# Attention's first unit dealt out anew among VectorE, ScalarE and GpSimd, with products of zeros on TensorE

## The edit

In unit 0 the high parts of k are copied head by head on ScalarE, not half by half; VectorE subtracts only head 0's low parts, and GpSimd head 1's (`second_low`), between its two chunks of q. The cluster rows are copied head by head on VectorE, and signalled one by one on both engines. GpSimd scales unit 1's q ahead of the zero fills. TensorE's wait at step 0 becomes three: step 0 waits for head 0's inputs and the first half of q, step 1 for head 1's, step 6 for q's second half. TensorE also multiplies zeros by zeros in 23 products of 128x128, into the bank that step 0's scores later overwrite.

```diff
@@ GpSimd
+            def scale(unit):
+                par = unit % 2
+                pool.wait_ge(raw_loaded[par][0], (unit // 2) * 16 + 16)
+                pool.wait_ge(cut_done, cuts(unit - 1))
+                g.tensor_scalar(qk_t[par][0], qk_t[par][0], SCALE, 0.0, ALU.mult, ALU.add).then_inc(q_scaled, 1)
+
+            def second_low(half):
+                cols = slice(half * HALF * P, (half + 1) * HALF * P)
+                pool.wait_ge(k0_high, 4 + 2 * half + 1)
+                g.tensor_tensor(k_clus[0][0:D, 1, cols], qk_t[0][1][D:P, cols], k_high[0][D:P, 1, cols].bitcast(F32), ALU.subtract).then_inc(k0_low_second, 1)
...
-            for chunk in range(2):
-                cut(0, chunk)
+            cut(0, 0)
+            for half in range(2):
+                second_low(half)
+            cut(0, 1)
+            scale(1)
             start(pool)
             for unit in range(1, s.UNITS):
                 for chunk in range(N_CUT):
@@ ScalarE
-            first_high(0)
+            first_high(0, 0)
             copy_close(0)
-            first_high(1)
+            first_high(0, 1)
             for half in range(2):
-                copy_rows(0, half)
+                first_high(1, half)
+            for half in range(2):
+                for h in range(2):
+                    first_rows(half, h)
@@ VectorE
             def first_low(half):
                 cols = slice(half * HALF * P, (half + 1) * HALF * P)
-                for h in range(2):
-                    own = slice(h * D, (h + 1) * D)
-                    dve.wait_ge(k0_high, 4 * half + 2 * h + 1)
-                    last = nc.vector.tensor_tensor(k_clus[0][0:D, h, cols], qk_t[0][1][own, cols], k_high[0][own, h, cols].bitcast(F32), ALU.subtract)
-                last.then_inc(k0_low, 1)
+                dve.wait_ge(k0_high, 2 * half + 1)
+                nc.vector.tensor_tensor(k_clus[0][0:D, 0, cols], qk_t[0][1][0:D, cols], k_high[0][0:D, 0, cols].bitcast(F32), ALU.subtract).then_inc(k0_low, 1)
+
+            def first_rows(h, half):
+                bank, cols = prep_bank(0, HOT[half]), slice(half * HALF * P, (half + 1) * HALF * P)
+                dve.wait_ge(prep_done, HOT[half] + 1)
+                nc.vector.tensor_scalar(k_clus[0][D:KR, h, cols], bank[(2 + h) * OHW:(3 + h) * OHW, 0:HALF * P],
+                                        PENALTY, -PENALTY, ALU.mult, ALU.add).then_inc(rows_dve, 1)
...
-            for half in range(2):
-                copy_rows(0, half)
+            for h in range(2):
+                for half in range(2):
+                    first_rows(h, half)
@@ TensorE
+            def keep_busy(count):
+                for _ in range(count):
+                    nc.tensor.matmul(psum[:, 0, 0:P], k["zeros"][:, 0:P], k["zeros"][:, 0:P], start=True, stop=True)
+
+            pe.wait_ge(const_done, 5)
+            keep_busy(3)
             pe.wait_ge(const_done, 8)
             pe.wait_ge(cent_link, 3)
             nc.tensor.transpose(prep[0:D, 0:P], cent_u[:, :], k["ident"][:, :]).then_inc(cent_turned, 1)
+            keep_busy(2)
             pe.wait_ge(cent_ready, 1)
...
             for slot in range(N_SLOT):
                 prepare(0, slot)
+                keep_busy((2, 11, 0, 5)[slot])
...
-                    if n == 0:
-                        pe.wait_ge(prep_act, (unit + 1) * N_ACT)
-                        pe.wait_ge(rows_dve, 2 * (unit + 1))
-                        pe.wait_ge(cut_done, cuts(unit))
-                        if unit == 0:
-                            pe.wait_ge(k0_high, 8)
-                            pe.wait_ge(k0_low, 2)
+                    if step == 0:
+                        pe.wait_ge(prep_act, 2)
+                        pe.wait_ge(rows_dve, 2)
+                        pe.wait_ge(cut_done, 1)
+                        pe.wait_ge(k0_high, 4)
+                        pe.wait_ge(k0_low, 2)
+                    elif step == 1:
+                        pe.wait_ge(prep_act, prepared_a(1))
+                        pe.wait_ge(rows_dve, prepared_b(1))
+                        pe.wait_ge(k0_high, 8)
+                        pe.wait_ge(k0_low_second, 2)
+                    elif step == UT // 2:
+                        pe.wait_ge(cut_done, cuts(0))
+                    elif n == 0:
+                        pe.wait_ge(prep_act, prepared_a(unit + 1))
+                        pe.wait_ge(rows_dve, prepared_b(unit + 1))
+                        pe.wait_ge(cut_done, cuts(unit))
```

More of the change, by code:

```diff
@@ L161, in cuts, with prepared_a, prepared_b @@
         return 2 + N_CUT * unit
+    def prepared_a(unit):
+        return unit * N_ACT + (2 if unit > 0 else 0)
+    def prepared_b(unit):
+        return 2 * unit + (2 if unit > 0 else 0)
     assert HALF == 3 and T == 6 and D == 64
@@ L237, in attention @@
         rows_dve = sem("rows_dve")
-        k0_high, k0_low = sem("k0_high"), sem("k0_low")
+        k0_high, k0_low, k0_low_second = sem("k0_high"), sem("k0_low"), sem("k0_low_second")
         q_scaled = sem("q_scaled")
@@ L286, in _ @@
                     sp.wait_ge(k0_low, 2)
+                    sp.wait_ge(k0_low_second, 2)
                 load_raw(unit)
@@ L301, in cut @@
                 cols = slice(half * HALF * P, (half + 1) * HALF * P)
[L302 to L305, removed]
+                if chunk == 0 and unit > 1:
+                    scale(unit)
                 if x == 0:
@@ L341, in copy_close, with first_rows @@
                 nc.scalar.activation(closeness[:, :], prep[:, 0:HALF * P], ACT.Copy).then_inc(prep_act, 1)
+            def first_rows(half, h):
+                bank, cols = prep_bank(0, HOT[half]), slice(half * HALF * P, (half + 1) * HALF * P)
+                act.wait_ge(prep_done, HOT[half] + 1)
+                nc.scalar.activation(q_clus[0][D:KR, h, cols], bank[h * OHW:(h + 1) * OHW, 0:HALF * P], ACT.Copy).then_inc(prep_act, 1)
             def copy_rows(unit, half):
@@ L349, in copy_rows, with first_high @@
                 last.then_inc(prep_act, 1)
-            def first_high(half):
+            def first_high(h, half):
                 cols = slice(half * HALF * P, (half + 1) * HALF * P)
-                for h in range(2):
-                    own, other = slice(h * D, (h + 1) * D), slice((1 - h) * D, (2 - h) * D)
-                    nc.scalar.activation(k_high[0][own, h, cols], qk_t[0][1][own, cols], ACT.Copy).then_inc(k0_high, 1)
-                    nc.scalar.activation(k_high[0][other, h, cols], qk_t[0][1][own, cols], ACT.Copy).then_inc(k0_high, 1)
+                own, other = slice(h * D, (h + 1) * D), slice((1 - h) * D, (2 - h) * D)
+                nc.scalar.activation(k_high[0][own, h, cols], qk_t[0][1][own, cols], ACT.Copy).then_inc(k0_high, 1)
+                nc.scalar.activation(k_high[0][other, h, cols], qk_t[0][1][own, cols], ACT.Copy).then_inc(k0_high, 1)
             act.wait_ge(raw_loaded[0][0], 16)
@@ L519, in prepare @@
                 elif slot == CENT_T:
-                    pe.wait_ge(prep_act, unit * N_ACT + 1)
+                    pe.wait_ge(prep_act, prepared_a(unit) + 1)
                     for j in range(HALF):
@@ L529, in prepare @@
                     elif unit > 0:
-                        pe.wait_ge(prep_act, unit * N_ACT + 2)
-                        pe.wait_ge(rows_dve, 2 * unit + 1)
+                        pe.wait_ge(prep_act, prepared_a(unit) + 2)
+                        pe.wait_ge(rows_dve, prepared_b(unit) + 1)
                     for j in range(HALF):
```

## The program it belongs to

```python
q_assign = np.argmax(np.einsum('bhsd,hcd->bhsc', q_n, c_n), axis=-1)
k_assign = np.argmax(np.einsum('bhsd,hcd->bhsc', k_n, c_n), axis=-1)
mask = q_assign[:, :, :, None] == k_assign[:, :, None, :]
scores = scale * np.matmul(q, k.transpose(0, 1, 3, 2))
scores = np.where(mask, scores, -1000000000.0)
...
attn = attn / (np.sum(attn, axis=-1, keepdims=True) + 1e-09)
return np.matmul(attn, v).astype(np.float32)
...
x = _moe_ref(x=x, **moe_kwargs)          # 8 experts, two for each row
return _moe2_ref(x=x, **moe2_kwargs)     # soft mixture
```

## The kernel as it stood

| | |
|---|---|
| time, median of 3 runs (lowest to highest) | 703.4 us (702.27 to 704.4) |
| the profiled execution's own time | 702.81 us |
| its span | 700.6 us |
| TensorE matmuls busy | 654.5 us, 93% |
| VectorE busy | 381.0 us, 54% |
| ScalarE busy | 319.8 us, 46% |
| GpSimd busy | 238.4 us, 34% |

### One profiled run, no edit

How to read it: one execution, slowest core, us unless ns; L and a number is a source line. 1 busy time by engine, 2 the same in 40 slices (tenths; PEclk the granted TensorE clock), 3 DMA queues, 4 the chain that set the end, 5 groups by cost and what they waited for, 6 DMA issues and landing times.

```text
span 700.6 us, 11063 instructions
## 1 busy us (share of the span) xinstructions
PE 654.5 (93%) x4068; PEld 551.1 (79%) x4068; DVE 381.0 (54%) x626; ACT 319.8 (46%) x567; POOL 238.4 (34%) x312
## 2 busy tenths in 40 slices
PE   2899999999999991899999999999999999989996
PEld 1777777767767771899999999999999999775443
DVE  6777797887878857445444353434444352114222
ACT  5576776766767843024344353434435252103012
POOL 8994837456390000440513305060412306110000
PEclk9999999999999995599999999999999999999999
DMA  8902020211201000275744619091643959749994
GB/s 282 354 2 69 22 91 18 75 36 56 91 1 47 1 23 24 65 219 191 234 106 158 181 64 274 2 289 49 209 130 133 267 211 305 261 108 405 386 382 189
DMA packets 48946, 105.23 MB, mean 150 GB/s; under 512 B 6216, under 2 KB 14408, under 8 KB 48896
## 3 DMA queue, kind: packets, MB, share of 16 engines
q1 hardware_dynamic: 40144, 86.17, 34.7%
q0 software_dynamic: 8752, 18.38, 11.1%
HBM read 87.54 MB, written 16.99 MB: 149 GB/s over the span
## 4 chain that ended last, share of the span: by engine, by line
PE 53%; DMA 3%; SPq 1%; DVE 1%; issue 0%; ACT 0%; POOLq 0%; DVEq 0%; ACTq 0%
PE psum_c L914 13%; PE psum_c L916 13%; PE psum_c L915 13%; DMA w_plain<-in_moe_w 2%; PE psum_d L1298 2%; PE psum_c L936 2%; PE psum_c L909 2%; PE psum_c L961 1%; PE psum_c L948 1%; PE psum_c L950 1%; PE psum_c L949 1%; SPq L1213 1%; PE psum_d L1235 1%; DMA y_sums<-y_rows,give 1%; DMA x<-y_sums 1%; PE psum_d L1244 1%
## 5 line engine op out<-in xcount | busy, mean ns | idle before, releaser
L892 POOL DMA_INDIRECT y_sums<-y_rows,give x32 | 52.1, 1628 | 205.0 <-ACT y_rows L1006 189.5
L462 DVE TENSOR_REDUCE row_max<-psum_a 128x1 f32<-128x768 f32 x96 | 91.6, 954 | 36.8 <-PE psum_a L553 36.2
L380 ACT ACTIVATE probs<-psum_a,row_max 128x768 f32<-128x768 f32 x96 | 86.5, 901 | 34.8 <-DVE row_max L462 33.8
L914 PE MATMUL psum_c<-x_hi,w_parts 128*128 128x416 f32 x256 | 91.5, 357 | 0.0
L916 PE MATMUL psum_c<-x_lo,w_parts 128*128 128x416 f32 x256 | 90.6, 354 | 0.0
L915 PE MATMUL psum_c<-x_hi,w_parts 128*128 128x416 f32 x256 | 90.5, 353 | 0.0
L1065 DVE SCALAR_TENSOR_TENSOR h_lo<-psum_c,h_hi 128x416 fp32r<-128x416 f32 x64 | 37.8, 591 | 96.0 <-ACT h_hi L1016 96.0
L1567 DVE TENSOR_TENSOR w_parts<-w_plain,w_parts 128x2048 fp32r<-128x2048 f32 x30 | 68.6, 2289 | 32.6 <-ACT w_parts L1545 32.6
L563 PE MATMUL psum_a<-ident,probs 128*128 128x128 f32 x576 | 82.4, 276 | 3.0 <-DVE p_t L466 3.0
L1016 ACT ACTIVATE h_hi<-psum_c 128x416 fp32r<-128x416 f32 x64 | 33.2, 519 | 104.2 <-PE psum_c L916 104.2
L914 PE MATMUL psum_c<-h_hi,w_parts 128*128 128x416 f32 x224 | 79.9, 357 | 0.0
(11 more groups left out here) (239 smaller groups left out, 1074.3 us busy)
## 6 DMA issues: line engine op xcount, KB each, us to landing
w_plain<-in_moe_w SPq DMA_DIRECT2D x34, 1024.0 KB, 11.7
w_plain<-in_moe_w SPq DMA_DIRECT2D x11, 2048.0 KB, 14.1
soft_extra<-in_moe_w SPq DMA_DIRECT2D x2, 2048.0 KB, 24.7
y_sums<-zeros POOLq DMA_DIRECT2D x13, 256.0 KB, 10.1
early_room<-in_q SPq DMA_DIRECT2D x8, 384.0 KB, 4.8
early_room<-in_k SPq DMA_DIRECT2D x8, 384.0 KB, 5.0
early_room<-in_v SPq DMA_DIRECT2D x16, 192.0 KB, 2.5
x_rows<-x_all SPq DMA_DIRECT2D x8, 384.0 KB, 3.5
```

Source lines behind the costliest of these rows:

```text
L380: nc.scalar.activation(probs[step % RING][:, :, :], sc[step % 2], ACT.Exp, bias=row_max[:, step % 4:step % 4 + 1], accum_out=den[:, step % ...
L462: nc.vector.tensor_reduce(row_max[:, step % 4:step % 4 + 1], sc[step % 2], AX.XY, ALU.max, negate=True).then_inc(max_done, 1)
L892: nc.gpsimd.indirect_dma_start(out=dram["y"], out_offset=bass.IndirectOffsetOnAxis(ap=give[:, t:t + 1], axis=0), in_=y_rows[:, t, :], in_o ...
L914: nc.tensor.matmul(out, hi, a_hi, start=first, stop=False)
```

## Timing with the edit

New time over old: 1.0017, so close to no change.

The changed kernel took 704.5 us (median of 20 runs, 702.86 to 706.51) against 703.32 us before (20 runs, 702.27 to 704.71): a ratio of 1.0017, 95% interval 1.0009 to 1.0024.

What follows compares the result with a forecast made beforehand. GpSimd's cuts were taken to gate unit 1, so most of the earlier start becomes idle time; the entry gains 1 us, carried where TensorE is the limit: 703.4 - 1.0 = 702.4 us, range 700.4 to 704.3.

Steps and rivals of the forecast that it cites:

- The setup: Before the first scores: half of VectorE's 4.4 us leaves, so step 0 starts some 2.2 us earlier, near 14.8 us.
- The gate: Entry to unit 1: GpSimd's added subtractions make its cuts end 1.5 to 2.2 us later, at 44.1 to 44.8 us.
- relief: GpSimd's chain before unit 1: some time won back as VectorE touches memory less at the same moments; no size given.
- The step that failed: TensorE's entry to unit 1 moves from 45.37 to about 44.4 us; 1 us gained is carried to the end.
- gain of the zeros: Unit 0: zeros may have TensorE running at its faster pace sooner, giving another 1 to 2 us.
- forecast arrival: End of unit 0: TensorE arrives near 41.5 to 43 us and waits for GpSimd's cuts, idle before step 12.
- The named danger: Slow zeros delay one-hot transposes, GpSimd meets VectorE; unit 1 enters 2 to 3 us later: 705.8 us; over 0.3% slower: 0.10.

## Looking back

### Why the prediction was wrong

The prediction was 702.4 us, 0.14% faster, within 700.4 to 704.3; measured were 704.5 us, 0.17% slower than 703.32.

**The main cause.** TensorE now arrives at attention's second unit before GpSimd has cut that unit's inputs, waits 4.05 us, and its granted clock falls to 0.50, the 1.2 GHz level, until 50 us. The wait itself still ended 0.62 us ahead of before (entry at 44.75 instead of 45.37 us); the slow clock cost 2.50 us. The cost can be read from one stretch that holds the same work of the kernel in all six profiles, from TensorE's entry into the second unit (unit 1) to the products that compare the third unit's rows with the centroids (the cluster products for unit 2):

| kernel | idle at the entry, us | entry, us | entry to cluster products, us | ratio to before |
|---|---|---|---|---|
| before | none | 45.37 | 8.95 | 1 |
| changed | 4.05 | 44.75 | 11.45 | 1.0017 |
| changed, 14 more zero products in the wait | 0.54 | 44.59 | 8.95 | 0.9976 |
| changed, GpSimd's zero fills behind the cuts | none | 42.30 | 8.95 | 0.9940 |
| changed, without its zero products | 1.34 | 45.02 | 8.93 | 0.9979 |
| changed, head 1's low parts back on VectorE | none | 45.18 | 8.97 | 1.0000 |

Only the changed kernel needs 11.45 us. Fourteen products of zeros in the wait, which bring nothing to the result and leave the entry in place, took the kernel from 0.17% slower than before to 0.24% faster (interval 0.14 to 0.35%; 701.25 us against 703.8 us in that comparison). The Trainium skill, "TensorE: Matmul & The Clock Gate", section "What's actually happening", says that "the default state is throttled, and activity releases the throttle". The traces agree with a fall during idleness: granted 0.83 in the idle stretch, 0.50 behind it, 1.00 throughout where the zeros run.

**The setup: right.** Half of VectorE's 4.4 us on low parts and row copies was expected to leave the path, and the first scores to start near 14.8 us; they started at 14.78. The zeros were expected to bring 1 to 2 us within unit 0 by the faster pace; without them TensorE comes to the last products of that unit 3 us later (41.52 against 38.55 us), so that was undersized. TensorE was through at 40.7 us, ahead of the 41.5 to 43 us forecast.

**The gate: right.** GpSimd's cuts of unit 1 were expected to end at 44.1 to 44.8 us and did at 44.50, 1.86 us later than before, inside the 1.5 to 2.2 us forecast. The two added subtractions took 2.58 us, more than the 2.0 expected, and GpSimd's other cuts of unit 0 some 0.8 us less, a relief that was forecast without a size. With GpSimd's zero fills moved behind the cuts these ended at 36.76 us, TensorE entered unit 1 at 42.30 us without waiting, and the kernel took 699.21 us.

**The step that failed: "The entry to unit 1 moves from 45.37 to about 44.4 us: 1 us gained, carried through a stretch where TensorE is the limit."** The entry moved to 44.75, close enough. But the wait was priced as harmless, an early arrival that turns into idle time, and the stretch behind it was summed at the pace of before. What the wait does to TensorE's clock stood at nothing in the sum: 4.05 us of idleness were followed by 2.50 us of loss on slower products, and 0.62 us of lead became 1.88 us of lag. The undersized gain of the zeros had its part in it. By the forecast arrival, 41.5 to 43 us, TensorE would have waited 1.4 to 2.9 us; without the zeros it waited 1.34 us, and the clock held.

**The lag on its way to the end.** In the two profiled executions it was 1.82 us at the start of the experts' stage and 1.17 us at the last load of weights, behind a stretch in which the DMA engines are full. Behind that load the changed kernel's execution lost more: about 1.0 us while its clock fell once again (granted 0.66 from 687 to 692 us, 1.00 in the other five profiles), and 1.1 us after its last row on VectorE. So these two spans differ by 3.3 us (703.9 against 700.6) and the times by 2.86, while the medians differ by 1.18. How much of a lag or a lead at the entry reaches the end is thus not shown.

**The named danger did not come.** The eleven zeros ahead of the one-hot transposes (the last products that the cluster rows wait for) held nothing back: those transposes start at 12.41 us (12.59 before), 0.86 us after the last zero. Without any zeros they start at 11.57 us, 0.84 us sooner, and step 0 does so by as much (13.95 instead of 14.78 us). Some 0.3 us of that lies with the two zeros ahead of the transposes of the closeness values, which start 0.40 us behind those values (8.01 us) instead of 0.06 (7.57 us). Another 0.44 us are one VectorE operation that took 1.00 us instead of 0.56 where, started later, it met a subtraction on GpSimd (last section). The five zeros behind the one-hot transposes end 0.38 us before step 0 starts. The loss came from TensorE arriving too early at unit 1, not too late.

**What stays open.** The leads do not add up to the run times. With zeros in the wait the kernel leads the profile of before by 0.78 us at the cluster products for unit 2, by 1.51 us at the last load of weights and by 1.82 us in the profiled execution's time; its runs lead by about 1.7 us by the ratio (0.24% of 703.8) and 2.55 us by the medians. With no zeros these are 0.37, 0.56 and 1.05 us, and 1.5 and 1.91 us. So a lead can also grow on its way, and where it does was not traced.

### What to carry to other kernels

Where a stage is made to start earlier, look for the next engine that gates it and compare the two arrival times: what arrives early waits, and on TensorE a wait can cost more than it looks, when the products behind it run at the lower clock (here 2.50 us behind a wait of 4.05 us, and nothing behind one of 1.34 us). Put the work that nobody awaits yet (here 7.8 us of issuing zero fills) behind the chain that gates the next stage; that alone made the changed kernel 0.77% faster by the ratios (0.994 / 1.0017, the former from 4 runs). And judge products that only keep TensorE busy by the stage that they serve: the 23 zeros sped up the first unit by 3 us, and since the gate behind it hardly moved (entry at 45.02 us without them, 44.75 with them), taking them all out made the kernel faster.

### What the runs showed of the hardware

TensorE's clock fell after some waits and not after others. It fell with 4.05 us of idleness at unit 1's entry and with 2.63 us between steps 0 and 1 (low parts on VectorE), and held through 1.34 and 0.54 us. But ahead of step 2 the same 1.02 us of idleness stands in two kernels with the same products on TensorE up to there, and the granted clock differs. Busy time by stretch, 17.8 to 21.1 us, of the changed kernel and then of the one with the fills behind the cuts:

```profile
17.80:21.10 3.30, 3.29 (x24) 2.82 (x28) 2.28 (x4) 2.77 (x6) 3.17 (x5) 1.00 1.04 372
```

```profile
17.80:21.10 3.30, 3.27 (x12) 3.18 (x13) 1.26 (x2) 1.94 (x4) 2.97 (x5) 0.51 1.04 386
```

Twice as many products are done in the first. The two differ ahead of it as well: the eleven zeros before the one-hot transposes took 2.90 us in the first and 3.65 us in the second, so the order of the products alone doesn't fix the pace. What decided it isn't settled by these runs.

The column of the granted clock can mislead at the start of an execution. In the kernel before, the pair of products at 17.01 us took 0.98 us, as long as a pair at a granted 0.50 elsewhere, and the row of that stretch shows 1.00:

```profile
17.00:19.00 2.00, 1.99 (x6) 2.00 (x7) 0.33 (x1) 0.00 (x0) 2.00 (x5) 1.00 1.02 346
```

There the durations of the products tell the pace; the pair at 26.20 us took 0.62 us.

Of an operation on GpSimd and one on VectorE that overlap, the later one took longer here. The same two operations, both with two inputs in SBUF, met in opposite order in the kernel without zeros and in the changed one:

```profile
9.69 0.56 DVE L455 TENSOR_TENSOR ceq<-ceq,desc_c 128x384 f32<-128x384 f32 x1
9.73 1.37 POOL L340 TENSOR_TENSOR w_parts<-early_room,w_parts 64x384 fp32r<-64x384 f32 x1
```

```profile
9.66 1.00 POOL L340 TENSOR_TENSOR w_parts<-early_room,w_parts 64x384 fp32r<-64x384 f32 x1
...
10.08 1.00 DVE L455 TENSOR_TENSOR ceq<-ceq,desc_c 128x384 f32<-128x384 f32 x1
```

Where VectorE's starts first it takes 0.56 us and GpSimd's 1.37; where GpSimd's starts first it takes 1.00 and VectorE's 1.00. The subtractions of 64x384 show it too: 1.00 us on GpSimd when the kernel was under way, 1.29 us (2.58 for two) beside VectorE's cluster work; on VectorE 1.23 us each (2.45 for two) beside GpSimd's cuts, where 0.60 us is its shortest row in the kernel before. The Trainium skill, "GPSIMD Engine Reference", section "Specifications", names contention for shared SBUF interfaces when VectorE's instruction has two SBUF inputs, as these have; the durations agree with that, though no run took one of the two engines away.
